# Last pair of an attention pipeline: W operand halves formed and stored sooner, x operands later, third slot loaded ahead of the x store

**Profile.** One profiled execution on the slowest core, in us unless ns is written; L12 is line 12 of the kernel. 1 busy time (PEld: TensorE's weight loads), 2 busy tenths in 40 slices (PEclk: granted clock), 3 DMA queues, 4 the chain that ended last, 5 costly groups with the idle time before them and its releaser, 6 DMA issues.

```text
span 1132.4 us, 21780 instructions
## 1 busy us (share of the span) xinstructions
PE 1111.4 (98%) x7776; PEld 1034.3 (91%) x7776; DVE 617.9 (55%) x1445; ACT 566.5 (50%) x1025; POOL 448.1 (40%) x391
## 2 busy tenths in 40 slices
PE   6999999999997999999999999999999999999998
PEld 6999999999997998888888888988988989889887
DVE  5888988989882333543543545653443543543311
ACT  5888888888883343343343354443333333333222
POOL 3555565655652253353353354322222122122122
PEclk9999999999998999999999999999999999999999
DMA  4554545445555677776776778785465465464261
GB/s 120 160 165 154 163 164 162 160 161 170 176 205 194 230 297 250 256 288 235 259 274 247 260 285 307 249 307 188 171 240 188 168 242 188 165 249 165 108 213 67
DMA packets 86865, 233.45 MB, mean 206 GB/s; under 512 B 10240, under 2 KB 18432, under 8 KB 84736
## 3 DMA queue, kind: packets, MB, share of 16 engines
q1 hardware_dynamic: 86784, 232.37, 58.3%
HBM read 184.63 MB, written 47.71 MB: 205 GB/s over the span
## 4 chain that ended last, share of the span: by engine, by line
PE 97%; DMA 1%; DVE 0%; SPq 0%; ACT 0%; POOL 0%; issue 0%; POOLq 0%; DVEq 0%; ACTq 0%
PE h_ps L723 28%; PE y_ps L773 18%; PE y_ps L777 18%; PE turned L691 13%; PE scores L681 8%; PE turned L660 8%; PE h_ps L750 4%; DMA slot<-ws 0%; DMA k_raw<-kT_dram 0%; DMA q_raw<-qT_dram 0%; DVE probs L1079 0%; POOL kk_lo L554 0%; POOL qq L548 0%; SPq L387 0%; DVE probs L1064 0%
## 5 line engine op out<-in xcount | busy, mean ns | idle before, releaser
L635 POOL TENSOR_TENSOR g_lo<-g,g_hi 128x512 fp32r<-128x512 f32 (+1 forms) x160 | 186.9, 1189 | 521.9 <-ACT g_hi L992 521.9
L723 PEld LDWEIGHTS h_ps<-x_ops,slot 128*128 128x128 f32 x2688 | 338.9, 191 | 11.5
L723 PE MATMUL h_ps<-x_ops,slot 128*128 128x256 f32 x2688 | 342.1, 282 | 0.0
L691 PE MATMUL turned<-v_nat,probsT 128*128 128x65 f32 (+1 forms) x1440 | 177.7, 270 | 0.0
L691 PEld LDWEIGHTS turned<-v_nat,probsT 128*128 128x128 f32 x1440 | 172.4, 192 | 0.0
L1079 DVE SCALAR_TENSOR_TENSOR probs<-probs,thresh,expo 128x576 f32<-128x576 f32 x144 | 136.8, 950 | 11.0 <-ACT expo L874 10.9
L874 ACT ACTIVATE expo<-probs,neg_max 128x576 f32<-128x576 f32 x144 | 111.7, 776 | 29.0 <-DVE probs L1079 22.3
L1064 DVE TENSOR_SCALAR_CACHE_REDUCE probs<-scores,consts 128x576 f32<-128x576 f32 x144 | 117.1, 813 | 12.2 <-PE turned L660 7.7
L773 PE MATMUL y_ps<-g_hi,wout_lo 128*128 128x512 f32 (+1 forms) x320 | 119.3, 373 | 0.0
L773 PE MATMUL y_ps<-g_hi,wout_hi 128*128 128x512 f32 (+1 forms) x320 | 119.3, 373 | 0.0
L773 PE MATMUL y_ps<-g_lo,wout_hi 128*128 128x512 f32 (+1 forms) x320 | 118.9, 371 | 0.0
(11 more groups left out here) (79 smaller groups left out, 1599.0 us busy)
## 6 DMA issues: line engine op xcount, KB each, us to landing
slot<-ws SPq DMA_DIRECT2D x80, 1024.0 KB, 5.3
slot<-ws SPq DMA_DIRECT2D x64, 768.0 KB, 7.3
ws<-slot SPq DMA_DIRECT2D x16, 1024.0 KB, 4.6
ws<-prep SPq DMA_DIRECT2D x16, 1024.0 KB, 9.8
k_raw<-kT_dram SPq DMA_DIRECT2D x64, 144.0 KB, 2.8
w_block<-w_in_dram SPq DMA_DIRECT2D x32, 256.0 KB, 4.1
wout_raw<-w_out_dram SPq DMA_DIRECT2D x32, 256.0 KB, 3.4
v_nat<-v_dram SPq DMA_DIRECT2D x32, 162.5 KB, 2.3
```

Source lines behind the costliest of these rows:

```text
L635: pool.tensor_tensor(g_lo[:, q % 2, fi, 0:width], g[:, fi, 0:width], g_hi[:, q % 2, fi, 0:width].bitcast(F32), ALU.subtract).then_inc(g_lo ...
L691: last = pe.matmul(slot[:, BANK + OCOL:BANK + OCOL + width], probsT[:, side, j * P:(j + 1) * P], values(j), start=(j == 0), stop=(j == QB ...
L723: last = pe.matmul(h_ps[:, bank, 0:HALF_T], slot[:, q % 3, wp, a, kb * P:(kb + 1) * P], x_ops[:, b, xp, kb * HALF_T:(kb + 1) * HALF_T], st ...
```

**Old kernel.**

- median of 3 runs (lowest to highest): 1134.52 us (1132.67 to 1136.33)
- profiled execution, its own time: 1134.21 us
- its span in the profile: 1132.4 us
- TensorE matmul busy (PE): 1111.4 us, 98%
- VectorE (DVE) / ScalarE (ACT) / GpSimd (POOL) busy: 617.9 / 566.5 / 448.1 us
- chain that ended last: PE 97%, DMA 1%
- `slot<-ws` transfers: 80 of 1024 KB, 64 of 768 KB
- `ws<-slot` transfers: 16 of 1024 KB, median 4.6 us to landing
- `w_block<-w_in_dram` transfers: 32 of 256 KB, median 4.1 us to landing

**Computes.**

```python
# q, k, v: (4, 8, 576, 64); moe w_in (512, 2048), w_out (2048, 512); the same for moe2
scores = scale * q @ k.T                       # per head
scores = where(scores >= max(scores) - tau, scores, -1e9)
attn = exp(scores - max(scores)); attn /= attn.sum(-1) + 1e-9
x = (attn @ v).transpose(0, 2, 1, 3).reshape(2304, 512)
h = x @ w_in;   x = (h * clip(h + 3, 0, 6) / 6) @ w_out      # layer 1
h = x @ w_in2;  out = (h - tanh(h)) @ w_out2                 # layer 2
```

**Patch.** Only the last pair and what follows it are touched. In the last pair ScalarE rounds the two parts of the W operand half in steps 2 and 3 (before: 5 and 7), and GpSimd forms their low parts behind masks 3 and 4 (before: 6 and 8). The two x operands of chunk 0 move the other way: ScalarE in steps 5 and 6 (before: 2 and 3), GpSimd behind masks 6 and 7 (before: 3 and 4). SyncE's store of the last half and the load of slot 2 are issued inside the last pair, ahead of the x store of the last pair but one; before, they stood behind the pair, the load of slot 2 behind the x store of the last pair.

```diff
-X_HI_STEPS = (2, 3)
+LAST_HI_STEPS = (2, 3)
+X_HI_STEPS = (5, 6)
...
+                if last:
+                    store_half(0, PAIRS - 1, slot[:, 2, :, 0:4, :])
+                    load_slot(2)
                 if not first:
                     store_x(i - 1, 1 - par)
 
             pairs(sp, pair)
-            store_half(0, PAIRS - 1, slot[:, 2, :, 0:4, :])
             store_x(PAIRS - 1, 1)
-            load_slot(2)
             load_block(1, 0)
...
                 if last:
                     for n in range(2):
                         behind_mask(3 + n)
-                        split_x(n)
+                        split_half(i, raw, lo, hi, n)
...
                 split_w1_out(i, par)
-                behind_mask(6)
-                split_half(i, raw, lo, hi, 0)
-                if not last:
+                if last:
+                    for n in range(2):
+                        behind_mask(6 + n)
+                        split_x(n)
+                else:
+                    behind_mask(6)
+                    split_half(i, raw, lo, hi, 0)
                     behind_mask(7)
                     pool.wait_ge(a_lo_done, 2 * i + 1)
                     q_lo(2 * i + 3, 1)
                     pool.wait_ge(q_ready, 2 * i + 4)
-                behind_mask(8)
-                split_half(i, raw, lo, hi, 1)
+                    behind_mask(8)
+                    split_half(i, raw, lo, hi, 1)
...
-                    if w in HI_STEPS:
-                        n = HI_STEPS.index(w)
+                    hi_steps = LAST_HI_STEPS if last else HI_STEPS
+                    if w in hi_steps:
+                        n = hi_steps.index(w)
                         round_half(i, par == 0, slot[:, 1 + par, 0, 0:4, :], n, 2)
```

**Estimate beforehand.** The prediction took TensorE to bound the kernel, idle while waiting for slot 2; 9.35 us gained less 1.6 us for slot 3's wait gave 7.8 us, so 1126.7 us, range 1124.0 to 1130.3.

**Effect.** The edit hardly moved the run time (-0.26%).

The changed kernel took 1131.59 us (median of 20 runs, 1128.12 to 1135.77), the kernel before 1134.46 us (20 runs): a ratio of 0.9974, 95% interval 0.9964 to 0.9985. That is 2.9 us faster, 0.26%.

A forecast was written before the change was run, and what follows sets the result against it.

The forecast's parts named there:

- What bounds the kernel there: Before hidden(2), TensorE idles for slot 2's load: removing 6.89 us of idle time and 2.46 us of slow clock gains 9.35 us.
- The early slot 2: Last half formed about 8 us sooner; its store and slot 2's load land near 348 us, before the last transpose ends at 354.63.
- The late x operand: Second x operand of chunk 0, behind a late mask, is ready at 344.96 us, just before hidden(0) at 345.50: cost about 0.
- the wait for slot 3: hidden(3), due at 363.2 us, waits for slot 3 landing near 365: 1.5 to 2 us, perhaps too short for the clock to fall.
- The case named as the strongest way to no gain: Slot 3 lands near 368 us: 4.5 us wait, 2.5 us slow clock, 1 us for late x operands; about 1133 us.

**Why the prediction was wrong.**

**The main cause.** `hidden(2)` and `hidden(3)` are the first matmuls that read slots 2 and 3. The change removed the wait of 6.9 us before `hidden(2)`, and the next transfer in the same queue took most of it back: the load of slot 3 wasn't there when `hidden(3)` was due. TensorE waited 4.6 us for it (4.0 us in a second profile), and the 24 matmuls behind the wait ran on a lowered clock, 4.63 us instead of 2.87 (5.49 in the second). With the change kept and slot 3's load moved directly behind the x store of the last pair, ahead of the w block and the x of chunk 1, that wait and those slow matmuls were gone. The stretch from the last pair's late transposes (343.67 us in the profile of before, 348.26 in that of the change) to the end of `hidden(3)` then took 22.35 us, against 28.69 with the change and 31.71 before, and the kernel 1127.84 us. Of 9.36 us that could be gained there, the change got 3.02.

**What bounds the kernel there.** The prediction said that TensorE stands idle for slot 2, and that this with the slow clock behind it is worth 6.89 + 2.46 = 9.35 us. That was right: the run with both waits gone measured 9.36 us. Not all of the 2.46 us is clock: behind waits of 1.9 to 2.2 us, at a granted clock of 1.00, the same 24 matmuls took 3.12 to 3.14 us and not 2.87, so some 0.26 us belong to any wait.

**The early slot 2.** The prediction had slot 2 land ahead of the last transpose. That was right: it was issued at 347.92 us and landed 5.7 us later, on a trace in which the last transposes ended at 359.22 us, and `hidden(2)` followed them with no wait.

**The late x operand.** The prediction had the second x operand, now formed behind a late mask, cost about 0. That was right. Its low part was done at 348.29 + 1.27 = 349.56 us, and the product that needs it started at 349.90 us, directly behind the work ahead of it: 1.64 us after the late transposes began, as before the change (343.67 to 345.31). With only slot 2's load put back behind the last x store, so that the operand steps and the early store of the last half were left, the kernel took 1134.8 us, a ratio of 1.0002.

**The step that failed: the wait for slot 3.** The prediction saw this wait and made it 1.6 us; it was 4.6, and the slow clock that it took to be unlikely came with it, 1.76 us more. Together 6.35 us instead of 1.6, and 9.35 - 6.35 = 3.0 us is what was measured. The due time of `hidden(3)`, 363.2 us on the time scale of the profile of before (the profiles are laid over each other at the late transposes), was right. The size failed in how the landing of slot 3 was worked out, as bytes issued over one rate: 2.9 MB at 385 GB/s from 357.5 us gives 365 us. On the same scale slot 3 landed at 367.1 to 367.7 us.

The run that held slot 4's load back until slot 3 had landed moves only those 2.9 MB, and there the miss can be taken apart; slot 3 landed at 366.9 us on that scale, 1.9 us later than 365.

- The end: in the last 3.4 us only 0.54 MB moved, which takes 1.4 us at 385 GB/s. That is 2.0 us of the miss. The share of busy transfer engines fell to 0.65 for 2 us and to 0.04 at the last, and the last of slot 3's 16 parts landed 1.05 us behind the fifteenth. The sum of bytes over a rate takes all engines to finish together. Why one lags isn't settled.
- The rate: for 4 us under the w block and the x loads it was 300 to 327 GB/s, not 385, which is 0.7 us more. The 385 GB/s had been measured while the x loads moved too: in that stretch of the kernel before, 361.50 to 366.90 us, 1077 of 1382 packets were under 2 KB, and in the 4 us with slot 4 held back it was 758 of 980. So the small packets of the x loads don't explain the lower rate by themselves, and its cause stays open.
- The start: 357.5 us, for which the prediction gave no row, was late. The x store was issued at 355.61 us, and in the run with slot 4 held back 0.34 MB of the 2.9 had moved by the time that answers to 357.5. That gave some 0.9 us back, by luck.

In the changed kernel itself slot 4's load moves beside the end of slot 3, so these shares can't be read there; its wait was 0.2 to 0.8 us longer. Slot 3 took 9.62 and 9.04 us from issue to landing, and 8.87 us with slot 4 held back. The kernel before had a row that would have sized it: its own load of slot 3, issued behind slot 2, the w block and the x loads, took 9.3 us from issue to landing. Issued at 362.66 - 4.59 = 358.07 us, that gives, as an estimate, a landing near 367.4 us.

**The case named as the strongest way to no gain** was slot 3 near 368 us, a wait of 4.5 us and 2.5 us of slow clock. That is nearly what happened, without the 1 us for late x operands that was added to it. It was treated as unlikely, though the estimate's own margin was small: 2 to 3 us of error in the landing of slot 3 separated the two cases.

**Which part of the change paid.** The prediction priced the change as one. With slot 2's load ahead of the last x store, and no operand step moved, the kernel took 1129.22 us, a ratio of 0.9961 (0.9947 to 0.9975), against 0.9974 for the whole change; the operand steps and the early store without it gave nothing. Forming and storing the last half early took a wait of 2.2 us from `hidden(2)` and handed it to `hidden(3)`, where slot 3's landing, fixed by a queue that starts with the x store, bounded anyway. One wait of 4.0 to 4.6 us then lowered the clock where two of 2.2 us hadn't. The early forming is worth 2.2 us only with slot 3 loaded first (stretch of 22.35 against 24.55 us, one profile each; the medians, 1127.84 and 1126.34 us, don't show it).

**What to carry to other kernels.**

When a wait for a transfer is taken away, work out the due time of each of the next consumers and set it against the landing of its own transfer: all of them move up by the gain, and their transfers don't. Put transfers into a queue by the time at which they are needed; here moving one load, that of slot 3, ahead of the w block and the x of the next chunk was worth 6.3 us in the traces and 3.75 us in the medians, more than the whole change either way. For the landing of a transfer behind others, take the time from issue to landing of one in such a place (here 9.3 us in the kernel before), not the bytes over one rate: the last engine to finish sets the landing.

**What the runs showed of the hardware.**

The shortest waits, three of about 2 us, cost no clock; all longer ones did. In each case 24 matmuls follow: behind 1.93 and 2.18 us they took 3.14 us, behind the third, of 2.2 us, 3.12 us, and the granted clock was 1.00; behind 3.8, 4.0 and 6.8 us they took 5.49 us, behind 6.9 us 5.33 us, and behind 4.59 us 4.63 us, at a granted clock of 0.50 to 0.64. So the cost isn't the same each time: the wait of 4.59 us cost less clock than that of 3.8 us. In the profile with 4.0 us of wait the clock fell during it, in the one with 4.59 us only behind it. Windows of the second profile of the changed kernel and of the first, the last 1.5 and 2.3 us of the wait and then the slow stretch:

```profile
365.30:366.80 1.50, 0.00 (x0) 0.00 (x0) 0.00 (x0) 0.00 (x0) 0.00 (x0) 0.70 1.02 418
366.80:372.30 5.50, 5.47 (x25) 5.48 (x26) 0.42 (x1) 0.47 (x1) 0.00 (x0) 0.50 0.60 238
```

```profile
370.00:372.30 2.30, 0.00 (x0) 0.00 (x0) 0.00 (x0) 0.00 (x0) 0.00 (x0) 1.00 1.02 417
372.30:377.00 4.70, 4.67 (x26) 4.68 (x27) 0.42 (x1) 0.48 (x2) 0.00 (x0) 0.64 0.62 248
```

The start varied in the same way. The same instruction, the late transposes of the last pair, began between 342.24 and 348.26 us in the eight profiles, with a granted clock between 0.83 and 1.00 over the first 40 us; behind `hidden(3)` the eight agree within 0.3 us. The Trainium skill, TensorE: Matmul & The Clock Gate, Part 1, says that the number of slow matmuls at the start changes from run to run of one kernel. These profiles agree: the changed kernel's two had a granted clock of 0.61 and of 1.00 from 20 us on (20 to 30 us in the one, 20 to 40 us in the other). For a change of a few microseconds a stretch between two fixed instructions told more than the spans or the medians of four to nine runs.
